# Two store slots for each block sum, w1 scaled on ScalarE, and splits begun earlier

## The diff under test

- `h_out` has seven slots instead of four: two each for C11, C21 and C22 by the parity of f, one for C12. ScalarE copies the partial sums straight into the slot, and VectorE adds in place; `p7_sb` and `u2_sb` are gone.
- The scaling of w1 by `g_ln` moves from GpSimd (32 operations) to ScalarE (32 operations), and GpSimd's order of sums and low parts is changed, as is the order of the first steps on all engines.
- The variance is one matmul with a row as its result, stored as one row; before, it was three matmuls with columns as results, stored word by word.
- The sum over four k blocks for the mean is one reduction in place of three additions; steps of the plans are moved by a few places.
- In the last macro the loads for the second product are spread over f = 1 to 5.
- The low parts of w2 for P5 and P3 move from VectorE to GpSimd.
- In the last macro of the second product, the split of the first y is begun at P3, and the last sums of C12 and C21 come after the split of w_in. The high part of w_out moves from GpSimd to ScalarE.

```diff
+H_SLOT = {C11: (0, 6), C12: (1, 1), C21: (2, 3), C22: (4, 5)}
+H_SLOTS = 7
...
-REST_LO_AT = {(0, 0): P2, (0, 1): P6, (2, 0): P5, (3, 0): P3, (5, 0): P4}
+REST_LO_AT = {(0, 0): P2, (1, 1): P6, (5, 0): P4}
+POOL_LO = (P5, P3)
...
-              dict(hi1=12, lo1=13, mean=15, centre=16, square=17, sqsum=19, var=23),
-              dict(hi1=39, lo1=40, mean=42, centre=43, square=44, sqsum=49, var=54), raw=(44, 46, 47))
+              dict(hi1=12, lo1=13, mean=16, centre=16, square=17, sqsum=22, var=27),
+              dict(hi1=39, lo1=40, mean=42, centre=43, square=44, sqsum=49), raw=(44, 45, 45))
...
     def stored_before(m, f, c):
 
-        if c == C11:
-            return 16 * ((m - 1) * FP + f + 2)
-        return 16 * (m * FP + f + 2)
+        slots = len(set(H_SLOT[c]))
+        macros = m - 1 if c == C11 else m
+        return 16 * (macros * (FP // slots) + f // slots + (2 if slot_of(f, c) < 4 else 0))
...
             def store_var(h):
                 sp.wait_ge(var_kept, h + 1)
-                sp.dma_start(var_dram[bass.ds(h * GH, GH), :].rearrange("g p -> p g"), var_sb[:, :],
-                             allow_slow_non_contiguous=True).then_inc(var_stored, 16)
+                sp.dma_start(var_dram[bass.ds(h * GH, GH), :].rearrange("g p -> (g p)").unsqueeze(0),
+                             var_sb[0:1, :]).then_inc(var_stored, 16)
...
-            def weight_scaled(f, blocks):
-                for block in blocks:
-                    k = 2 if block in (RAW_A12, RAW_A22) else 0
-                    raw = w1_raw[f][:, 1, block, :].rearrange("p (k n) -> p k n", n=P)
-                    nc.gpsimd.tensor_tensor(raw, raw, g_sb[:, k:k + 2].unsqueeze(2).to_broadcast([P, 2, P]),
-                                            ALU.mult).then_inc(w1_scaled, 1)
...
             for f in range(FP):
-                weight_scaled(f, (RAW_A22, RAW_A21))
+                weight_lo_early(f)
+                if f in (1, 2, 3, 4):
+                    weight_sums(f - 1)
+                if f == 5:
+                    weight_lo_late(0)
+            for f in range(4, FP):
                 weight_sums(f)
-                if f:
-                    weight_lo_late(f - 1)
-            weight_lo_late(FP - 1)
-
+                weight_lo_late(f - 3)
+            for f in range(FP - 3, FP):
+                weight_lo_late(f)
...
+            for p in POOL_LO:
+                for part in range(PARTS):
+                    tiles = part_tiles(part)
+                    pool.wait_ge(w2h_done, W2_HI_ORDER.index((p, part)) + 1)
+                    nc.gpsimd.tensor_tensor(w2l[p][:, tiles, :], w2_raw[p][:, tiles, :], w2h[p][:, tiles, :].bitcast(F32),
+                                            ALU.subtract).then_inc(w2l_pool, 1)
...
             for f in range(GT):
-                nc.gpsimd.tensor_copy(woh[:, f, :], wo_raw[f // 4][:, f % 4, :]).then_inc(woh_done, 1)
...
-                for i in range(GH):
-                    mm = nc.tensor.matmul(ps_var(i), ln_sq[:, group_cols(i)], mean_col[:, :], start=True, stop=True)
-                mm.then_inc(var_done, 1)
+                nc.tensor.matmul(ps_var(), mean_col[:, :], ln_sq[:, :], start=True, stop=True).then_inc(var_done, 1)
...
+            def weight_scaled(f):
+                if f == 0:
+                    act.wait_ge(small_in, 32)
+                act.wait_ge(w1_in[f], 16)
+                for blocks, first in (((RAW_A12, RAW_A22), 2), ((RAW_A21, RAW_A11), 0)):
+                    for k in range(2):
+                        raw = w1_raw[f][:, 1, blocks[0]:blocks[1] + 1, k * P:(k + 1) * P]
+                        nc.scalar.mul(raw, raw, g_sb[:, first + k:first + k + 1]).then_inc(w1_scaled, 1)
...
                 if j == 2:
                     act.wait_ge(p7_done, n + 1)
-                    need(act, c22_added, n)
-                    nc.scalar.copy(p7_sb[:, :], bank(BK_E)).then_inc(p7_copied, 1)
+                    need(act, h_stored[slot_of(f, C22)], stored_before(m, f, C22))
+                    nc.scalar.copy(h_out[:, slot_of(f, C22), :], bank(BK_E)).then_inc(p7_copied, 1)
...
+                        if last and p == P3:
+                            split_y(0, 0, sub, 16)
...
-                for k in range(1, KC):
-                    if k == 1:
-                        dve.wait_ge(x_done, g + 1)
-                    else:
-                        dve.wait_ge(gsum_step, g * (KC - 2) + k - 1)
-                    add = nc.vector.tensor_tensor(ln_sum[:, cols], x_new[:, 0, cols] if k == 1 else ln_sum[:, cols],
-                                                  x_new[:, k, cols], ALU.add)
-                    add.then_inc(gsum_done if k == KC - 1 else gsum_step, 1)
+                dve.wait_ge(x_done, g + 1)
+                nc.vector.reduce_sum(ln_sum[:, cols], x_new[:, :, cols].rearrange("p k n -> p n k"), AX_X).then_inc(gsum_done, 1)
...
                 n = m * FP + f
                 dve.wait_ge(p4_done, n + 1)
                 dve.wait_ge(u2_copied, n + 1)
-                dve.wait_ge(h_stored[C21], stored_before(m, f, C21))
-                nc.vector.tensor_tensor(h_out[:, C21, :], bank(BK_E), u2_sb[:, :], ALU.add).then_inc(c21_added, 1)
+                to = h_out[:, slot_of(f, C21), :]
+                nc.vector.tensor_tensor(to, bank(BK_E), to, ALU.add).then_inc(c21_added, 1)
...
-            add_d21(NM - 1)
-            scale_sum(NM - 1, C21)
-            add_x(NM - 1, C21)
+            down(NM - 1, last=True)
             for k in range(KC):
                 dve.wait_ge(wih_done, k + 1)
                 nc.vector.tensor_tensor(wil[:, k, :], wi_raw[:, k, :], wih[:, k, :].bitcast(F32),
                                         ALU.subtract).then_inc(wil_done, 1)
...
+            scale_sum(NM - 1, C12)
+            add_x(NM - 1, C12)
+            add_d21(NM - 1)
+            scale_sum(NM - 1, C21)
+            add_x(NM - 1, C21)
```

More of the change, by code:

```diff
@@ L159, in build @@
     r_sb = at("r_sb", [P], F32, ln_at)
+    var_sb = at("var_sb", [NT], F32, ln_at + 2 * 4 * NT)
     t1, t2 = place("t1", [2, NT]), place("t2", [2, NT])
     early_end = used[0]
[L162 to L165, removed]
+    h_at = used[0]
+    h_out = place("h_out", [H_SLOTS, NT])
+    prob_first = at("prob_first", [4 * G2], F32, h_at + 4 * 4 * NT)
     w2l = {p: at(f"w2l{p}", [KP, BW], F32R, w1_at + i * W2_BLOCK) for p, i in LO_PLACE.items()}
@@ L438, in _, with stored_all @@
                     load_qk(GM + 1)
-                if f == 6:
+                if f == 4:
                     store_var(0)
+            def stored_all(macros):
+                for c in range(4):
+                    for f in range(len(set(H_SLOT[c]))):
+                        need(sp, h_stored[slot_of(f, c)], stored_before(macros, f, c))
             def late_stores(m, f):
@@ L492, in last_loads @@
                     sp.wait_ge(x_stored, 16 * NH)
[L493 to L495 removed]
+                    stored_all(1)
                     load_h(h_b22, b22_in, 0, 1, FP)
[L497 removed]
                 if f == 2:
@@ L595, in _ @@
             load_b21(0)
-            sp.wait_ge(h_stored[0], 16 * ((NM - 1) * FP + 2))
-            for c in (C12, C21, C22):
-                sp.wait_ge(h_stored[c], 16 * (NM * FP + 2))
+            stored_all(NM)
             load_r(r_a, 0, 0)
@@ L871, in macro @@
                                 variance(m * 2 + 2 + half)
-                        if is_first(m) and s == FIRST_VAR:
-                            variance(1)
+                        if s == OWN_VAR:
+                            variance(m * 2 + 1)
                         unit_product(m, f, j)
@@ L899, in _ @@
             values_and_scores(None, 5)
-            turn(3)
             warm(WARM[7])
             for f in range(FP):
+                first_pass(f)
+                if f == 0:
+                    turn(3)
                 if f == 1:
@@ L907, in _ @@
                     values_and_scores(4, 6)
+                    turn(5)
                 if f == 3:
-                    turn(5)
-                if f == 4:
                     variance(0)
+                    values_and_scores(5, None)
                 if f == 5:
-                    values_and_scores(5, None)
+                    turn(6)
                 if f == 6:
-                    turn(6)
-                if f == 7:
                     feature_mean(1)
-                first_pass(f)
             macro(0)
@@ L983, in gate_up @@
                         pe.wait_ge(yl_done, b * KC + k + 1)
+                        if isinstance(b, int) and b == 0:
+                            pe.wait_ge(wil_done, k + 1)
                     wh, wl = wih[:, k, f * P:(f + 1) * P], wil[:, k, f * P:(f + 1) * P]
@@ L1081, in keep_c11 @@
                 need(act, h_stored[slot], stored)
-                nc.scalar.activation(h_out[:, slot, :], bank(BK_A if slot == C11 and not is_first(m) else BK_A + f % 2),
+                nc.scalar.activation(h_out[:, slot, :], bank(BK_A + f % 2 if is_first(m) else BK_A),
```

(36 more changed lines are left out.)

177 lines of the change are left out of this document (94 added, 83 removed).

## The computation

```python
# 8 x 576 tokens, 8 heads of 64; everything float32
attn = block-local softmax attention, chunks of 64 tokens   # q, k, v: (8, 8, 576, 64)
x = attn.transpose(0, 2, 1, 3).reshape(8, 576, 512)

mu = np.mean(x, axis=-1, keepdims=True)
var = np.mean((x - mu) ** 2, axis=-1, keepdims=True)
xn = (x - mu) / np.sqrt(var + 1e-06) * g_ln
x = x + np.maximum(xn @ w_ch1, 0.0) @ w_ch2          # 512 -> 2048 -> 512

h = np.maximum(x @ w_in, 0.0)                         # 512 -> 1024
conv_out = 3-tap depthwise convolution of h along the sequence (conv_w)
gate = 1.0 / (1.0 + np.exp(-conv_out))
out = h * gate @ w_out                                # 1024 -> 512
```

## Baseline

| | before |
|---|---|
| measured, median of 3 | 1333.76 us (1330.3 to 1335.3) |
| profiled execution | 1333.17 us, span 1331.3 us |
| TensorE matmul busy | 1243.6 us (93%) |
| VectorE / ScalarE / GpSimd busy | 921.3 / 551.6 / 108.6 us |
| DMA packets | 72876, of these 11816 under 512 B |

### Its profile

One profiled execution on the slowest core, in us unless ns is written; L12 is line 12 of the kernel. 1 busy time (PEld: TensorE's weight loads), 2 busy tenths in 40 slices (PEclk: granted clock), 3 DMA queues, 4 the chain that ended last, 5 costly groups with the idle time before them and its releaser, 6 DMA issues.

```text
span 1331.3 us, 24025 instructions
## 1 busy us (share of the span) xinstructions
PE 1243.6 (93%) x9130; PEld 1178.6 (89%) x9130; DVE 921.3 (69%) x1313; ACT 551.6 (41%) x904; POOL 108.6 (8%) x114
## 2 busy tenths in 40 slices
PE   6858899999999997899999999997899999999999
PEld 6858789898889997799999999997789989989987
DVE  6766755657566542889898988986966666666661
ACT  2534443545445442653444444444633333333330
POOL 3795000000000000000000000002300000000000
PEclk9969989999999998999999999998899999999999
DMA  8225556364656448426364363534101101101001
GB/s 317 76 49 149 152 141 178 126 168 175 164 173 162 139 147 299 160 96 205 134 206 162 133 219 117 194 122 148 36 17 60 68 16 59 67 16 59 32 16 56
DMA packets 72876, 166.85 MB, mean 125 GB/s; under 512 B 11816, under 2 KB 44144, under 8 KB 69232
## 3 DMA queue, kind: packets, MB, share of 16 engines
q1 hardware_dynamic: 72816, 166.03, 38.7%
HBM read 99.91 MB, written 66.10 MB: 125 GB/s over the span
## 4 chain that ended last, share of the span: by engine, by line
PE 74%; DVE 13%; DMA 6%; issue 3%; POOL 2%; ACT 2%; SPq 0%; DVEq 0%; ACTq 0%; POOLq 0%
PE ps L710 23%; PE ps L712 22%; PE ps L711 22%; DMA h_scratch<-h_out 6%; PE ps L739 2%; DVE conv L1746 1%; DVE ln_sum L1395 1%; PE ps L773 1%; PE ps L722 1%; DVE ln_sq L1404 1%; DVE row_max L1371 1%; PE ps L879 1%; DVE h_out L1448 1%; PE ps L790 1%; DVE prob L1374 1%
## 5 line engine op out<-in xcount | busy, mean ns | idle before, releaser
L710 PE MATMUL ps<-tt,w1s 128*128 128x384 f32 x688 | 247.0, 359 | 41.5 <-DVE h_out L1448 16.7
L712 PE MATMUL ps<-tt,w1s 128*128 128x384 f32 x688 | 236.3, 343 | 0.0
L711 PE MATMUL ps<-tt,w1s 128*128 128x384 f32 x688 | 236.2, 343 | 0.0
L710 PE MATMUL ps<-hh,w2h 128*128 128x384 f32 x672 | 224.9, 335 | 4.0 <-DVE hl L1598 2.2
L712 PE MATMUL ps<-hh,w2l 128*128 128x384 f32 x672 | 224.5, 334 | 0.0
L711 PE MATMUL ps<-hl,w2h 128*128 128x384 f32 x672 | 224.5, 334 | 0.0
L710 PEld LDWEIGHTS ps<-tt,w1s 128*128 128x128 f32 x688 | 133.5, 194 | 53.4 <-DVE h_out L1448 20.8
L711 PEld LDWEIGHTS ps<-tt,w1s 128*128 128x128 f32 x688 | 134.0, 195 | 0.0
L712 PEld LDWEIGHTS ps<-tt,w1s 128*128 128x128 f32 x688 | 133.7, 194 | 0.0
L710 PEld LDWEIGHTS ps<-hh,w2h 128*128 128x128 f32 x672 | 126.1, 188 | 5.5 <-issue 3.8
L711 PEld LDWEIGHTS ps<-hl,w2h 128*128 128x128 f32 x672 | 126.2, 188 | 0.0
(11 more groups left out here) (138 smaller groups left out, 2483.4 us busy)
## 6 DMA issues: line engine op xcount, KB each, us to landing
h_scratch<-h_out SPq DMA_DIRECT2D x192, 192.0 KB, 3.2
h_b<-h_scratch SPq DMA_DIRECT2D x24, 1536.0 KB, 6.9
qk_sb<-in_qk SPq DMA_DIRECT2D x31, 512.0 KB, 3.7
x_scratch<-x_new SPq DMA_DIRECT2D x12, 768.0 KB, 5.3
x_res<-x_scratch SPq DMA_DIRECT2D x24, 384.0 KB, 3.1
x_scratch<-x_res SPq DMA_DIRECT2D x24, 384.0 KB, 6.0
y_raw<-x_scratch SPq DMA_DIRECT2D x8, 1152.0 KB, 5.7
out<-o_sb SPq DMA_DIRECT2D x36, 256.0 KB, 2.0
```

The costliest lines, as they stand in the source:

```text
L710: nc.tensor.matmul(o, wh, xh, start=first, stop=False, skip_group_check=onto)
L711: nc.tensor.matmul(o, wh, xl, start=False, stop=False, skip_group_check=onto)
L712: return nc.tensor.matmul(o, wl, xh, start=False, stop=last, skip_group_check=onto)
```

## Measured

The edit saved 4.0% of the run time.

The changed kernel takes 1279.16 us (1278.69 to 1280.27, 3 runs) against 1333.76 us; the ratio is 0.9597 with a 95% interval of 0.9566 to 0.9628. The profiled execution has a span of 1276.9 us against 1331.3 us.

The account below looks back on a forecast made before the run. TensorE was taken to bound the kernel, so gains come from its idle stretches: 12 + 10 + 7 + 2 + 2 = 33 us off 1333.8, about 1301; predicted 1302 us, 8 in 10 between 1288 and 1318.

Parts of the forecast that it names:

- The sign: Whole kernel: predicted faster, by over 0.5% at 0.95, within 0.5% at 0.03, slower by over 0.5% at 0.02.
- the term for the stores: First product: two slots and the variance as one row win back 12 of 16.7 us of TensorE's waits for additions.
- the clock: Stretches with TensorE idle time: granted clock, 0.76, 0.89 and 0.93, should rise a little, worth 2 us.
- the one row of TensorE's waits: First product: TensorE's largest wait, for the additions of L1448, 16.7 us in 13 waits; 12 us credited.
- the start: From 60 to 110 us: moving 32 scalings of w1 from GpSimd to ScalarE, credited with 10 us.
- that reduction: Sum for the mean: one reduction replacing three additions takes work off VectorE, counted only as slack.
- The end: End of second product: the 7.9 us wait for the split of y falls to about 1 us, 7 us back.
- The slower side: Scalings block ScalarE's order at the start, GpSimd and VectorE slow each other in second product: 1342 us; chance 0.02.

## Review

### Why the prediction had the right sign and too small a size

The forecast was 1302 us with a range of 1288 to 1318; the kernel takes 1279.16 us, 54.6 us less than before and not 32. The sign was right, the sum was too small. The step that failed most is the term for the stores: 12 us for two slots and the variance, where undoing both cost 34. Two more failed in the same direction: the clock, put at 2 us, and the moved places of the plan, which had no term.

**The main cause.** The measured gain comes mostly from two things that keep stores of h (the block sums of the first product) from holding up that product: the variance is made and stored as one row instead of as three columns written word by word, and each block sum has two slots. With both undone in the changed kernel it takes 1313.41 us, 34 us more (29 us by the ratios, 0.9812 against 0.9597). Of the two the variance is the larger. Put alone into the kernel before it gives 1313.25 us, a ratio of 0.9804, while the two slots alone give 1324.98 us, 0.9893. With only the variance undone the changed kernel takes 1299.6 us, and with only the slots undone 1283.76 us, about 5 us more, which the ratio does not tell apart (0.9588, interval 0.9562 to 0.9613) and the trace shows in the last macro (64.0 against 59.3 us). That the way is through the stores is seen in the chain that ended last: it passes through stores of h for 82 us before, for none after, and for 85.5 us with both undone.

**Where 12 us were credited for slots and variance, undoing both cost 34.** I took the one row of TensorE's waits that names the additions into the single slot (16.7 us) and credited 12 of it. Two things were wrong with that. The order was wrong: I named the slots as the gain and the variance as a help to the stores behind it. Behind one column store of the variance (that of macro 2, put back into the changed kernel) the DMA engines stood up to fully busy at 15 to 31 GB/s for about 6 us, and the five stores of h issued around it took 11.8 us to land in the median, against 2.3 us with the row. The base was wrong too. In 100 us of the steady first product TensorE was idle for 4.9 us before and 0.1 after; the row that I took stood for 2.4 us of it, the rest had other names or none. Over the whole first product TensorE's idle time fell by 27.3 us, and its busy time by another 17.1 us.

**The clock was given 2 us.** I had said that TensorE's clock should rise a little where it had idle time. At a granted clock of 0.76 from 60 to 110 us and of 0.89 from 110 to 200 us the matmuls before held about 8 us of busy time each beyond full speed (31.94 x 0.24 and 77.01 x 0.11, estimates). After the change the granted clock there is 0.86 and 0.98, and TensorE's busy time over the whole span is 16.4 us less. This is not a cause beside the others: the runs that put a cause back contain its share of the clock (with variance and slots undone 0.98 over the span instead of 0.988, with the three additions 0.983). It is what pricing by idle time alone leaves out.

**The number of single words is not the cause by itself.** The Trainium skill, "DMA: Bandwidth & Descriptors", section "Specifications", gives 512 B as the least transfer for line rate and says that below it the engine reads, modifies and writes. That rule does not tell the two forms of single words apart: with the row kept and 384 words written one by one besides, from one partition, the kernel had 11828 packets under 512 B, as many as before, and took 1283.55 us, 16 us less than the old form, with no gap of TensorE behind the store. What in the old form is dear, its columns over 128 partitions, the places where they land, its three matmuls and their copy or the moved wait, was not separated; that the DMA engines move almost nothing behind it is shown, the reason is not.

**The order on VectorE was not priced at all.** I read the moved places of the plan as nothing. With the plan as before the changed kernel takes 1290.41 us, 11 us more, and its first product 427.3 us from the first to the last sum C22 instead of 414.8. The additions that TensorE waits for are at the last step of a tile and the first step of the next. The new plan keeps the softmax off that last step; with the old one TensorE waits 11.3 us for these additions, in 15 waits, instead of 2.9 us in four, though no store holds them. The intervals of the ratios overlap (0.9605 to 0.9654, 0.9566 to 0.9628); by the marks the loss is clear, 414.2 us being what this stretch took on the same chip in a variant that leaves it alone.

**Where the start was given 10 us, moving the scaling was worth about 4.** GpSimd was the busiest engine from 60 to 110 us, and I took that for the limit. With w1 scaled on GpSimd and the old order at the start, the kernel takes 1283.39 us (ratio 0.9588, which does not tell it apart), and the first sum C22 is only 1.6 us later. The start gained 7.7 us up to that mark, and the trace puts it elsewhere: with the three additions for the mean put back, the kernel takes 1287.47 us and the mark moves by 9.7 us. I had counted that reduction only as slack. Where VectorE works alone it is even a loss: the reduction takes 1078 ns, the three additions 865 ns. But up to 110 us a group of additions that ran beside an instruction of GpSimd took 2.4 to 4.2 us, one that did not took 0.9 us, and the reduction never more than 1.10 us; and they lie in the chain from attention to the first operand. The Trainium skill, "GPSIMD Engine Reference", section "Key points", says that GpSimd shares its memory interfaces with VectorE and that they are in each other's way when VectorE's instruction has two inputs there. The trace agrees: an addition has two such inputs, and one that began beside a GpSimd instruction of 2.92 us took 2.70 us instead of 0.28; the reduction has one and is not slowed.

**The end came out in its term; the seam gave most of it back.** The wait of 7.9 us for the split of y is gone, and the stretch from the last sum d_p of the second product to the end is 7.3 us shorter, as the 7 us said. But the seam from the first to the second product is 5.1 us longer (50.5 against 45.4), and TensorE's waits for the low parts of h over the whole kernel rose from 3.9 to 8.3 us. The trace shows why: two low parts of w2 now run on GpSimd there, and twice VectorE's subtractions for h beside them took 5.6 us a pair instead of 1.82. The first of the two, the GpSimd work beside it, and a pair without:

```profile
511.10 5.59 DVE L1636 TENSOR_TENSOR hl<-h_b,hh 128x768 fp32r<-128x768 f32 x2 [0.85 <-ACT hh L1215]
...
510.43 5.45 POOL L708 TENSOR_TENSOR w2l<-w_raw,w2h 128x1024 fp32r<-128x1024 f32 x2 [384.29 <-ACT w2h L1192]
...
506.69 1.82 DVE L1636 TENSOR_TENSOR hl<-h_b,hh 128x768 fp32r<-128x768 f32 x2
```

These 7.5 us of VectorE lie in a seam that is 5.1 us longer; no run put the low parts back. Nor did one put back the loads for the second product, which are now spread over the last macro. They may well have paid: that macro takes 59.3 us instead of 73.7, and with only the slots undone 64.0 us, while in the kernel before with the row alone, which has one slot too, it takes 70.8.

**The sum.** By the times, 34 us for slots and variance, 11 us for the plan, 8 us for the reduction, 4 us for the start and 2 us for end and seam make 59 us, against 54.6 measured. By the ratios the same pieces make only about 35 us, since those of the start, the reduction and the plan do not stand clear of the changed kernel's. The pieces were undone one at a time, and the changed kernel was not timed beside them; so slots and variance are shown by both measures, the plan and the reduction by time and trace, and the 4 us of the start are no more than likely.

**The slower side came only in small.** I had feared that the scalings would sit in ScalarE's order ahead of exponentials and copies. They cost ScalarE 13.6 us (32 of 501 ns, which overlap a little) at the start, where it rose from 23.59 to 38.50 us busy in the first 60 us; the longest wait of TensorE's matmuls for ScalarE in the first 110 us is 1.6 us. The other half of that fear, GpSimd's work slowing VectorE at the second product, came true in the seam, for the two pairs above.

### What to carry to other kernels

Price a stage by TensorE's idle time and its granted clock there, and not by one named wait: here the row with a name was 16.7 us, the first product got 27.3 us of idle and 17.1 us of busy time shorter, and the chain that ended last had 82 us in the stores. When stores land late, look at the DMA share beside the GB/s behind every small or scattered transfer before adding buffers: here making that transfer a row was worth more than the second slot, and once it was one, the second slot was worth about 5 us. In an in-order engine, keep long work off the step whose result the busiest engine takes next. Before work moves to GpSimd, look which additions and subtractions of VectorE will run beside it.

### What the runs showed of the hardware

- A store of three columns of 128 partitions, 1.5 KB in single words, was followed by about 6 us in which the DMA engines were 0.39 to fully busy at 15 to 31 GB/s; over the 12 us from its issue they were fully busy at 138 GB/s. 384 single words from one partition, beside a row store, left them at 0.79 and 217 GB/s over 12 us, the row store alone at 0.56 and 213 GB/s.
- An addition of 128x128 on VectorE with both inputs in SBUF took 0.28 us, and 2.70 us when it began 0.4 us after a GpSimd instruction of 2.92 us. Two subtractions of 128x768 took 1.82 us alone and 5.59 us beside two of GpSimd.
- A reduction of 128x512 over four blocks that lie 384 elements apart took 1078 ns on VectorE, and one over 64 neighbouring elements of a 128x512 tile 689 ns. The former kept its time (1052 to 1097 ns) beside GpSimd. Three additions in its place took 865 ns undisturbed and 2.4 to 4.2 us beside GpSimd.
- The scaling of 128x256 took 775 ns on GpSimd in the mean (656 in the median, up to 1326) and 501 ns on ScalarE.
